# Down-products of a fused two-layer kernel: two pairs at a time, and one group put first at a tile's end

## The chip, the cores and the metric

The kernel runs on one core of one Trainium2 chip. The metric is device time in microseconds (us) for one execution; it is the median of three runs. A core has several engines that each work through their own queue of instructions and meet only at semaphores: TensorE (PE) multiplies matrices, VectorE (DVE) and ScalarE (ACT) work element by element, GpSimd (POOL) does so too and issues some transfers, and SyncE (SP) issues the other transfers.

## The reference

Three steps follow one another on 8192 rows of 192 features.

```python
w = exp(weight - max); w = w / (sum(w) + 1e-9)          # 8 heads x 7 taps
x = causal 7-tap convolution of x along the sequence with w of the feature's head
h = x @ w_in1;   g = h / (1 + exp(-1.702 * h));   x = g @ w_out1      # 192 -> 2048 -> 192
h = x @ w_in2
P = a0 + a1*h + a2*h**2 + a3*h**3
Q = 1 + |b0|*|h| + |b1|*h**2
out = (P / (Q + 1e-6)) @ w_out2                                       # 2048 -> 192
```

All of it is in float32. "Layer 1" is the first pair of products with its gate, "layer 2" the second pair with the ratio P/Q.

## The kernel before

The rows are cut into 16 tiles of 512. The 2048 inner features are cut into 16 blocks of 128, and two blocks make a pair, so a tile has 8 pairs and each layer has 128 pairs in all. The program is one long sequence of steps `n = 8*i + s`, with `s` from 0 to 7, and every engine has its own `step` function. In step `n` TensorE does four things, in this order:

- the up-products (192 to 256 features) of layer 1, pair `n`, and of layer 2, pair `n - 10` (lines 329 to 332), in three float32r parts that use all 128 rows of the array;
- their remainders (line 356), which use 64 rows of the array each, so that one of layer 1 and one of layer 2 can run side by side. After them `h` is ready for ScalarE;
- the down-products of 64 output columns (`down_b`, line 382), into the bank `acc_b`. They are plain float32, in which one product of the program is two matmuls in the trace. The one of layer 2 (pair `n - 12`) and the one of layer 1 (pair `n - 1`) lie in two column halves of the array and run side by side;
- the down-products of 128 output columns: first layer 2's in plain float32 into `acc_a2` (line 362), and then layer 1's (`down_a_parts`, lines 375 to 377), three float32r parts for each of the pair's two blocks. The third part reads `g_low`, and each block's three wait for `g_low` of that block.

`g_low` is what float32r leaves of `g`. For pairs 10 and later it comes from two transfers for each block: SP copies `g` to `g_low` (line 299) as soon as the gate (ACT, line 615) is done, and when the copy has landed POOL issues a transfer that adds the negated high part to it (line 967). For pairs 0 to 9 VectorE computes it (line 849).

ScalarE computes for layer 2 a line (598), a square (609) and an absolute value (611), then layer 1's gate (615) and its negated high part (617), then two squares (638, 639) and the seed of a reciprocal (644). VectorE finishes the ratio in six operations (808, 810, 811, 832, 836, 846), and fits the convolution of the next tile (740) into steps 1 to 4. The gate for pair `n` overwrites the buffer of pair `n - 2`, so ScalarE waits in line 615 until TensorE has used that.

A tile of layer 1 is complete in step `s = 0` of the next tile (`S_X2`), when pair 7 has its down-products. There ScalarE takes the high part of `acc_a1` (line 625), and VectorE takes `acc_b` apart (800, 802) and the low part of `acc_a1` (839); the result is layer 2's input. In steps `n >= 128` only layer 2 is left ("the tail").

The order on every engine is the order in which the code is written; no planner is at work.

Of the kernel before, what the change touches and what calls it, by code (L numbers as in the profile page):

```python
# [13 lines left out]
P = 128  # L14
# [19 lines left out]
S_ACC2 = 3  # L34
# [19 lines left out]
def build_program(nc, x, weight, w_in1, w_out1, w_in2, w_out2, coef_a, coef_b, out):  # L54
# [37 lines left out]
    with ctx:  # L92
# [14 lines left out]
        for l, n in ((L1, "1"), (L2, "2")):  # L107
            l.up_a_hi = sb("up_a_hi" + n, [P, FF], F32R)
            l.up_a_lo = sb("up_a_lo" + n, [P, FF], F32R)
            l.up_b_hi = sb("up_b_hi" + n, [P, FF], F32R)  # L110
            l.x_a_hi = sb("x_a_hi" + n, [P, 2, NT], F32R)
            l.x_a_lo = sb("x_a_lo" + n, [P, 2, NT], F32R)
            l.x_b = sb("x_b" + n, [P, 2, NT], F32R)

            l.g = sb("g" + n, [P, 2, 2, NT])
            l.h = pb("h" + n, [P, 2, NT])
            l.acc_a = pb("acc_a" + n, [P, NT])


# [67 lines left out]
        h1_ready = sem("h1_ready"); g1_ready = sem("g1_ready"); g1_used = sem("g1_used")  # L187
# [5 lines left out]
        acc2_b_done = sem("acc2_b_done")  # L193
        y_last = sem("y_last")
        acc1_b_done = sem("acc1_b_done"); x2_b_hi_done = sem("x2_b_hi_done")
# [5 lines left out]
        g2_ready = sem("g2_ready"); g2_used = sem("g2_used")  # L201
# [10 lines left out]
        def last(duo):  # L212
            return duo == TOTAL - 1

# [107 lines left out]
        def _(pe):  # L322
# [35 lines left out]
            def down_a(d, slot):  # L358

                for k in range(2):  # L360
                    f = 2 * d + k
                    done = mm(L2.acc_a[:], L2.down[:, f, 0:P], L2.g[:, slot, k, :], start=f == 0, stop=f == STEPS - 1)  # L362
                return done
# [66 lines left out]
            def downs(i, s, v1, v2):  # L430
                e1, e2, slot1, slot2 = v1 % DUOS, v2 % DUOS, v1 % 2, v2 % 2
                if live(v1):
                    if v1 < DUOS and e1 % 2 == 0:
                        pe.wait_ge(down1_loaded[e1 // 2], 32)
                        pe.wait_ge(d1_hi, e1 // 2 + 1)
                        pe.wait_ge(d1_nlo, e1 // 2 + 1)
                    if e1 == 0:
                        wait(pe, x2_lo_done, 2 * i - 1)
                    pe.wait_ge(g1_ready, v1 + 1)
                if live(v2):  # L440
                    if v2 == 0:
                        pe.wait_ge(down2_loaded, 16 * CHUNKS)
                    if e2 == 0:
                        wait(pe, acc2_b_read, 2 * (v2 // DUOS))
                    if not last(v2):
                        pe.wait_ge(g2_ready, v2 + 1)
                for k in range(2):
                    if live(v2):
                        if last(v2):
                            pe.wait_ge(last_g2, k + 1)  # L450
                        done = down_b(L2, e2, slot2, k)
                        if e2 == DUOS - 1 and k == 1:
                            done.then_inc(acc2_b_done, 1)
                    if live(v1):
                        unit = down_b_apart if v1 < DUOS else down_b
                        done = unit(L1, e1, slot1, k)
                        if e1 == DUOS - 1 and k == 1:
                            done.then_inc(acc1_b_done, 1)
                if live(v2):
                    if e2 == 0:  # L460
                        wait(pe, acc2_a_read, v2 // DUOS)
                    down_a(e2, slot2).then_inc(g2_used, 1)
                if live(v1):
                    if e1 == 0:
                        wait(pe, x2_hi_done, i)
                        wait(pe, x2_lo_done, 2 * i)
                    down_a_parts(v1, slot1).then_inc(g1_used, 1)

            def step(i, s, p):
                n = i * DUOS + s  # L470
                u, v1, v2 = n - LAG_UP2, n - LAG_DOWN1, n - LAG_DOWN2
# [49 lines left out]
                downs(i, s, v1, v2)  # L521
                if last(v2 + 1):
# [17 lines left out]
        def _(act):  # L540
# [59 lines left out]
            def step(i, s, p):  # L600
# [11 lines left out]
                if live(n):  # L612
                    act.wait_ge(h1_ready, n + 1)
                    wait(act, g1_used, n - 1)
                    fn(L1.g[:, n % 2, :, :], L1.h[:], ACT.Gelu_apprx_sigmoid).then_inc(g1_ready, 1)  # L615
                    act.wait_ge(g1_ready, n + 1)
                    fn(g_nhi[:, n % 2, :, :], L1.g[:, n % 2, :, :], ACT.Copy, scale=-1.0).then_inc(g1_nhi_ready, 1)  # L617
                if s == S_ACC2 and 0 <= i - 2 < TILES - 1:
                    act.wait_ge(acc2_b_done, i - 1)
                    wait(act, y_transposed, 2 * (i - 2))  # L620
                    y_b_half(0)
# [25 lines left out]
                if ending and n == END:  # L647
                    act.wait_ge(acc2_b_done, TILES)
# [3 lines left out]
                if s == S_ACC2 and 0 <= i - 2 < TILES - 1:  # L652
                    y_b_half(1)
                    act.wait_ge(g2_used, DUOS * (i - 1))
                    fn(y_a[:], L2.acc_a[:], ACT.Copy).then_inc(acc2_a_read, 1)
# [56 lines left out]
        def _(dve):  # L712
# [73 lines left out]
            def step(i, s, p, conv, at):  # L786
                n = i * DUOS + s
                u, v, t = n - LAG_UP2, n - LAG_RATIO, i - 1
                h = h2_banks(n)[:]
                if s == S_X2 and tile_live(t):  # L790
                    dve.wait_ge(acc1_b_done, t + 1)
# [12 lines left out]
                if live(u):  # L804
                    tu, sk = t1[u % 2], sq[u % 2]
                    dve.wait_ge(t1_ready, u + 1)
                    dve.wait_ge(h2_read, u + 1)
                    tt(tu, tu, h, ALU.mult).then_inc(t2_ready, 1)  # L808
                    dve.wait_ge(t2_ready, u + 1)
                    stt(tu, tu, par[:, 1:2], h, ALU.add, ALU.mult).then_inc(t3_ready, 1)  # L810
                    stt(sk, ab, 1.0 + 1e-6, sk, ALU.add, ALU.add).then_inc(q_ready, 1)  # L811
                if live(v):
                    zv, gv, s2 = z_of(v), L2.g[:, v % 2, :, :], sq[v % 2]
                if last(v):

                    dve.wait_ge(s2_ready, v)
                    dve.wait_ge(seed_ready, v + 1)
                    for c in range(2):
                        tt(m[:, c, :], s2[:, c, :], seed[:, c, :], ALU.mult).then_inc(last_m, 1)
                    dve.wait_ge(z1_ready, v + 1)  # L820
                    for c in range(2):
                        dve.wait_ge(last_s1, c + 1)
                        stt(zv[:, c, :], s1[:, c, :], scale_c * d1, zv[:, c, :], ALU.add, ALU.mult).then_inc(last_z2, 1)
                    dve.wait_ge(g2_used, v - 1)
                    for c in range(2):
                        dve.wait_ge(last_s2, c + 1)
                        dve.wait_ge(last_z2, c + 1)
                        stt(gv[:, c, :], s2[:, c, :], d2, zv[:, c, :], ALU.add, ALU.mult).then_inc(last_g2, 1)
                elif live(v):
                    dve.wait_ge(s1_ready, v + 1)  # L830
                    dve.wait_ge(z1_ready, v + 1)
                    stt(zv, s1, scale_c * d1, zv, ALU.add, ALU.mult).then_inc(z2_ready, 1)  # L832
                    dve.wait_ge(s2_ready, v + 1)
                    dve.wait_ge(z2_ready, v + 1)
                    wait(dve, g2_used, v - 1)
                    stt(gv, s2, d2, zv, ALU.add, ALU.mult).then_inc(g2_ready, 1)  # L836
                if s == S_X2 and tile_live(t):
                    dve.wait_ge(x2_hi_done, t + 1)
                    tt(L2.x_a_lo[:, 1 - p, :], L1.acc_a[:], L2.x_a_hi[:, 1 - p, :].bitcast(F32), ALU.subtract)\  # L839
                        .then_inc(x2_lo_done, 1)  # L840
                if live(u):
                    dve.wait_ge(seed_ready, u + 1)
                    dve.wait_ge(t3_ready, u + 1)
                    if alone(n + 1):
                        dve.wait_ge(g2_ready, u)
                    stt(z_of(u), tu, par[:, 0:1], seed, ALU.add, ALU.mult).then_inc(z1_ready, 1)  # L846
# [6 lines left out]
                if n == END:  # L853
                    dve.wait_ge(g2_used, TOTAL)
                    dve.wait_ge(y_transposed, 2 * (TILES - 1))
                    nc.vector.tensor_copy(y_a[:], L2.acc_a[:]).then_inc(acc2_a_read, 1)  # L856
# [147 lines left out]
```

## Time and profile before

| | |
|---|---|
| median of 3 runs | 1317.78 us (1317.74 to 1318.6) |
| the profiled execution | 1320.08 us, its span 1318.3 us |
| PE busy | 1279.1 us (97% of the span) |
| DVE busy | 1126.2 us (85%) |
| ACT busy | 1093.1 us (83%) |
| POOL busy | 533.4 us (40%) |
| mean granted clock of TensorE | 0.993 |

"Busy" counts the time in which at least one instruction of the engine ran. Matmuls overlap in the trace, since one starts before the last has drained. So the distance from start to start is what a matmul costs. Line numbers are those of the kernel before. "PEld" is the loading of weights, which lies beside the matmuls. In square brackets stands the idle time ahead of an instruction and what ended it.

### The profile page before, as it was taken

Reading aid. Unit: us, or ns where it says so; the run is one execution under the profiler, and the core shown is the slowest. Engines: PE = TensorE matmul, PEld = TensorE weight load, DVE = VectorE, ACT = ScalarE, POOL = GpSimd, SP = SyncE. Lnnn points to the kernel's source line nnn. Section 1 sums busy time; section 2 is a strip of 40 time slices with the busy share of each in tenths; the row PEclk is TensorE's granted clock in tenths of the full one; section 3 lists DMA queues with packets and bytes.
Section 4 is the critical chain, followed back from the end, with each engine's and each line's share of the span. In section 5 each row is a group of like instructions: output and inputs, shape, how many; then the busy total and the mean of one; then the engine's idle time right before and its main releaser. Section 6 shows DMA issues by size and latency. Waiting matters only on the chain. (4 is left out here: it accounts for less than half of the span.)

```text
span 1318.3 us, 15217 instructions
## 1 busy us (share of the span) xinstructions
PE 1279.1 (97%) x5072; PEld 747.0 (57%) x5072; DVE 1126.2 (85%) x1233; ACT 1093.1 (83%) x1250; POOL 533.4 (40%) x383
## 2 busy tenths in 40 slices
PE   6999999999999999999999999999999999999786
PEld 3556556565665656556565665655556565565432
DVE  6668998989888898988989898898989889777886
ACT  6568898888888888888888888888888888888674
POOL 2414444344443444444444443444434444444221
PEclk9999999999999999999999999999999999999898
DMA  7234445545455554544545454454544555454000
GB/s 183 85 76 114 114 113 132 124 120 136 110 125 117 129 126 115 136 110 124 124 122 134 107 140 113 124 124 109 139 113 124 123 125 116 108 131 105 13 0 24
DMA packets 107822, 148.60 MB, mean 113 GB/s; under 512 B 20961, under 2 KB 45281, under 8 KB 107745
## 3 DMA queue, kind: packets, MB, share of 16 engines
q0 software_dynamic: 33984, 61.88, 27.5%
q1 hardware_dynamic: 73284, 85.75, 19.4%
q8 instruction: 40, 0.66, 0.2%
q14 instruction: 37, 0.30, 0.1%
q10 hardware_dynamic: 477, 0.01, 0.0%
HBM read 13.64 MB, written 6.29 MB: 15 GB/s over the span
## 5 line engine op out<-in xcount | busy, mean ns | idle before, releaser
L961 POOL TENSOR_TENSOR work<-work 128x1024 f32<-128x1024 f32 x127 | 305.1, 2402 | 538.2 <-ACT work L611 491.2
L967 POOL DMA_DIRECT2D g_low<-g_nhi x236 | 207.8, 1015 | 189.8 <-DMA g_low<-g 183.5
L382 PE MATMUL acc_b<-g,down 128*64 128x512 f32 x512 | 248.7, 608 | 11.5 <-DVE g L836 11.4
L362 PE MATMUL acc_a<-g,down 128*128 128x512 f32 x512 | 255.1, 621 | 0.0
L808 DVE TENSOR_TENSOR work<-work,h 128x1024 f32<-128x1024 f32 x128 | 156.3, 1221 | 112.3 <-ACT work L611 110.8
L382 PE MATMUL acc_b<-g,down_b 128*64 128x512 f32 x480 | 231.7, 605 | 0.0
L598 ACT ACTIVATE work<-h,par 128x1024 f32<-128x1024 f32 x128 | 142.5, 1113 | 97.7 <-PE h L356 93.2
L329 PE MATMUL h<-x_a_hi,up_a_hi 128*128 128x512 f32 x510 | 206.8, 406 | 11.1 <-DVE x_a_lo L839 5.5
L331 PE MATMUL h<-x_a_hi,up_a_lo 128*128 128x512 f32 x510 | 199.9, 392 | 0.0
L330 PE MATMUL h<-x_a_lo,up_a_hi 128*128 128x512 f32 x510 | 199.9, 392 | 0.0
L332 PE MATMUL h<-x_b,up_b_hi 128*128 128x512 f32 x510 | 199.6, 391 | 0.0
L638 ACT ACTIVATE work<-work 128x1024 f32<-128x1024 f32 x127 | 134.8, 1062 | 68.0 <-POOL work L961 68.0
L362 PEld LDWEIGHTS acc_a<-g,down 128*128 128x128 f32 x512 | 87.4, 190 | 166.4 <-issue 166.4
L810 DVE SCALAR_TENSOR_TENSOR work<-work,par,h 128x1024 f32<-128x1024 f32 x128 | 164.0, 1281 | 4.5
L811 DVE SCALAR_TENSOR_TENSOR work<-work 128x1024 f32<-128x1024 f32 x128 | 156.2, 1220 | 0.0
L836 DVE SCALAR_TENSOR_TENSOR g<-work 128x1024 f32<-128x1024 f32 x117 | 143.4, 1226 | 11.0 <-issue 0.5
L375 PE MATMUL acc_a<-g_nhi,down_nhi 128*128 128x512 f32 x256 | 150.0, 586 | 2.4 <-DVE g_low L849 1.7
L846 DVE SCALAR_TENSOR_TENSOR work<-work,par 128x1024 f32<-128x1024 f32 x117 | 149.7, 1279 | 1.1 <-ACT work L644 1.1
L615 ACT ACTIVATE g<-h 128x1024 f32<-128x1024 f32 x128 | 132.5, 1035 | 12.8 <-PE h L356 12.8
L832 DVE SCALAR_TENSOR_TENSOR work<-work 128x1024 f32<-128x1024 f32 x117 | 142.7, 1220 | 0.0
L617 ACT ACTIVATE g_nhi<-g 128x1024 fp32r<-128x1024 f32 x128 | 135.9, 1062 | 4.0
L382 PEld LDWEIGHTS acc_b<-g,down 128*64 128x64 f32 x512 | 59.8, 136 | 133.2 <-issue 119.5
(131 smaller groups left out, 1946.7 us busy)
## 6 DMA issues: line engine op xcount, KB each, us to landing
g_low<-g SPq DMA_DIRECT2D x236, 256.0 KB, 2.4
g_low<-g_nhi POOLq DMA_DIRECT2D x236, 256.0 KB, 3.8
out<-y_out SPq DMA_DIRECT2D x15, 384.0 KB, 3.0
x_in<-in_x SPq DMA_DIRECT2D x16, 256.0 KB, 3.1
x_in<-in_x SPq DMA_DIRECT2D x32, 64.0 KB, 2.7
work<-in_moe_w_in SPq DMA_DIRECT2D x8, 256.0 KB, 4.4
work<-in_moe_w_in SPq DMA_DIRECT2D x16, 128.0 KB, 4.6
x_b<-x_hb SPq DMA_DIRECT2D x30, 64.0 KB, 2.1
```

The source lines that it names most:

```text
L329: mm(h, l.up_a_hi[:, cols], l.x_a_hi[:, p, :], start=True, stop=False)
L330: mm(h, l.up_a_hi[:, cols], l.x_a_lo[:, p, :], start=False, stop=False)
L331: mm(h, l.up_a_lo[:, cols], l.x_a_hi[:, p, :], start=False, stop=False)
L332: mm(h, l.up_b_hi[:, cols], l.x_b[:, p, :], start=False, stop=False)
L362: done = mm(L2.acc_a[:], L2.down[:, f, 0:P], L2.g[:, slot, k, :], start=f == 0, stop=f == STEPS - 1)
L375: mm(acc, down_nhi[:, f, :], g_nhi[:, slot, k, :], start=f == 0, stop=False)
L382: return mm(acc_b[l.acc_row:l.acc_row + DB, :], l.down_b[:, f, :], l.g[:, slot, k, :], start=f == 0, stop=f == STEPS - 1)
L808: tt(tu, tu, h, ALU.mult).then_inc(t2_ready, 1)
L810: stt(tu, tu, par[:, 1:2], h, ALU.add, ALU.mult).then_inc(t3_ready, 1)
L811: stt(sk, ab, 1.0 + 1e-6, sk, ALU.add, ALU.add).then_inc(q_ready, 1)
L961: tt(m, sq[v % 2], seed, ALU.mult).then_inc(m_ready, 1)
L967: pool.dma_start(g_low[:, n % 2, k, :], g_nhi[:, n % 2, k, :], accum_op=ALU.add)\
```

## The change

The 64-column products are done in even steps only, for two pairs of each layer. The 128-column products of layer 2 are done in odd steps only, for two pairs. The 128-column ones of layer 1 stay one pair a step. In step `s = 0` they come ahead of the 64-column ones, right behind the remainder. Layer 2's `g` gets three buffers where it had two, semaphores are split for the two kinds of use, VectorE takes `acc_b` apart at the end of its step and no longer at the start, and the bank copies for the output are moved by a step.

```diff
-S_ACC2 = 3
+S_ACC2 = 4
...
+        L1.g = sb("g1", [P, 2, 2, NT])
+        L2.g = sb("g2", [P, 3, 2, NT])
...
+        def downs2_a(n):
+            if n >= TOTAL + 2:
+                pairs = [n - LAG_DOWN2]
+            else:
+                pairs = [n - LAG_DOWN2 - 1, n - LAG_DOWN2] if n % 2 else []
+            return [v for v in pairs if live(v)]
+
+        def downs2_b(n):
+            if n == TOTAL + 2:
+                pairs = [n - LAG_DOWN2 - 2, n - LAG_DOWN2 - 1, n - LAG_DOWN2]
+            elif n > TOTAL + 2:
+                pairs = [n - LAG_DOWN2]
+            else:
+                pairs = [n - LAG_DOWN2 - 2, n - LAG_DOWN2 - 1] if n % 2 == 0 else []
+            return [v for v in pairs if live(v)]
+
+        def downs1_b(n):
+            return [v for v in (n - LAG_DOWN1 - 1, n - LAG_DOWN1) if live(v) and n % 2 == 0]
...
-                downs(i, s, v1, v2)
+                if s == S_X2 and live(n - 1):
+                    downs_a(n)
+                    downs_b(n)
+                else:
+                    downs_b(n)
+                    downs_a(n)
...
 # ScalarE, ahead of the gate (line 615)
                     wait(act, g1_used, n - 1)
+                    wait(act, g1_b_used, n - 1)
...
 # VectorE, ahead of g of layer 2 (line 836)
-                    wait(dve, g2_used, v - 1)
+                    wait(dve, g2_a_used, v - 2)
+                    wait(dve, g2_b_used, v - 2)
```

In the rows below, which are in the order of the built program, `acc_b` and `acc_a1`, `acc_a2` are the banks of the sums, `down2`, `down_b1` and `down_nhi` are weights, and `g1_low_2` is the semaphore of `g_low`, buffer 1, first block.

TensorE, step `s = 0` of a tile, before: from the last remainder to layer 1's 128-column products.

```order
L356 MATMUL h2<-x_b2,up_b_lo 128x512
L382 MATMUL acc_b<-g2,down2 64x512 [waits g2_ready,g1_ready]
L382 MATMUL acc_b<-g1,down_b1 64x512
L382 MATMUL acc_b<-g2,down2 64x512
L382 MATMUL acc_b<-g1,down_b1 64x512
L362 MATMUL acc_a2<-g2,down2 128x512 x2
L375 MATMUL acc_a1<-g_nhi,down_nhi 128x512 [waits g1_low_2]
```

The same place now.

```order
L378 MATMUL h2<-x_b2,up_b_lo 128x512
L397 MATMUL acc_a1<-g_nhi,down_nhi 128x512 [waits g1_low_2]
L398 MATMUL acc_a1<-g_nhi,down_nlo 128x512
L399 MATMUL acc_a1<-g_low,down_hi 128x512
L397 MATMUL acc_a1<-g_nhi,down_nhi 128x512 [waits g1_low_3]
L398 MATMUL acc_a1<-g_nhi,down_nlo 128x512
L399 MATMUL acc_a1<-g_low,down_hi 128x512
L404 MATMUL acc_b<-g2,down2 64x512 [waits g2_ready,g1_ready]
```

The two waits for `g_low` stood behind four 64-column rows and two 128-column ones; now nothing stands between them and the remainder.

TensorE, an odd step, now: from the last remainder on. Before, an odd step had the same rows as the first block.

```order
L378 MATMUL h2<-x_b2,up_b_lo 128x512
L384 MATMUL acc_a2<-g2,down2 128x512 [waits g2_ready]
L384 MATMUL acc_a2<-g2,down2 128x512
L384 MATMUL acc_a2<-g2,down2 128x512 [waits g2_ready]
L384 MATMUL acc_a2<-g2,down2 128x512
L397 MATMUL acc_a1<-g_nhi,down_nhi 128x512 [waits g1_low_0]
```

No 64-column row is left in it, and layer 2 has the 128-column rows of two pairs.

## Rows read from the trace of the kernel before

**Rows 1.** First part of the page: busy time, share, instructions.

```profile
PE 1279.1 (97%) x5072; PEld 747.0 (57%) x5072; DVE 1126.2 (85%) x1233; ACT 1093.1 (83%) x1250; POOL 533.4 (40%) x383
```

**Rows 2.** Busy time by stretch: length, each engine, PE's granted clock, DMA share, GB/s.

```profile
300.00:1200.00 900.00, 899.30 (x3674) 533.66 (x3671) 789.38 (x846) 781.53 (x882) 388.13 (x280) 1.00 0.51 122
54.80:58.20 3.40, 3.40 (x9) 2.74 (x10) 0.85 (x2) 2.75 (x4) 2.41 (x2) 0.51 0.30 77
88.30:91.40 3.10, 2.54 (x9) 1.08 (x7) 2.70 (x5) 3.07 (x5) 0.92 (x1) 1.00 0.57 97
```

**Rows 3.** Timeline of PE, steps 31 and 32: start, length, instruction.

```profile
279.09 0.73 PE L356 MATMUL h<-x_b,up_b_lo 64*128 64x512 f32 x4
...
288.60 0.39 PE L332 MATMUL h<-x_b,up_b_hi 128*128 128x512 f32 x1
288.92 0.73 PE L356 MATMUL h<-x_b,up_b_lo 64*128 64x512 f32 x4
289.58 0.64 PE L382 MATMUL acc_b<-g,down 128*64 128x512 f32 x1
...
291.45 1.99 PE L362 MATMUL acc_a<-g,down 128*128 128x512 f32 x4
...
293.50 0.39 PE L376 MATMUL acc_a<-g_nhi,down_nlo 128*128 128x512 f32 x1
...
294.42 0.39 PE L377 MATMUL acc_a<-g_low,down_hi 128*128 128x512 f32 x1
```

**Rows 4.** Line 967 in 286.5 to 287.4 us: count, first and last start, landing.

```profile
L967 POOL DMA_DIRECT2D g_low<-g_nhi x2: 865/1022/1179, 286.6 to 287.2; - x2
  DMA g_low<-g: 1.2, 1
DMA to landing us min/median/max: 3.3/3.8/4.3
```

**Rows 5.** Waits in 300 to 1200 us: total, times, longest.

```profile
POOL g_low L967 <- DMA g_low<-g: 127.5, 93, 3.5
PEld acc_a L375 <- DMA g_low<-g_nhi: 2.2, 7, 0.7
```

**Rows 6.** Timeline of PE in step 9, where layer 1 is alone.

```profile
70.84 1.93 PE L382 MATMUL acc_b<-g,down_b 128*64 128x512 f32 x4
72.70 0.50 PE L375 MATMUL acc_a<-g_nhi,down_nhi 128*128 128x512 f32 x1
73.04 0.39 PE L376 MATMUL acc_a<-g_nhi,down_nlo 128*128 128x512 f32 x1
```

**Rows 7.** Timelines of ACT and DVE over one plain step, 704 to 714 us.

```profile
704.39 1.11 ACT L598 ACTIVATE work<-h,par 128x1024 f32<-128x1024 f32 x1 [0.97 <-PE h L356]
713.84 1.11 ACT L598 ACTIVATE work<-h,par 128x1024 f32<-128x1024 f32 x1
707.43 1.22 DVE L808 TENSOR_TENSOR work<-work,h 128x1024 f32<-128x1024 f32 x1
712.33 1.23 DVE L836 SCALAR_TENSOR_TENSOR g<-work 128x1024 f32<-128x1024 f32 x1
```

**Rows 8.** Timeline of ACT in step 32: the gate, and the start of step 33.

```profile
292.54 1.04 ACT L615 ACTIVATE g<-h 128x1024 f32<-128x1024 f32 x1
299.54 1.11 ACT L598 ACTIVATE work<-h,par 128x1024 f32<-128x1024 f32 x1 [0.82 <-PE h L356]
```

**Rows 9.** Timeline of PE at the start: waits in steps 7, 11 and 12.

```profile
54.78 0.77 PE L375 MATMUL acc_a<-g_nhi,down_nhi 128*128 128x512 f32 x1 [1.65 <-DVE g_low L849]
90.63 0.50 PE L375 MATMUL acc_a<-g_nhi,down_nhi 128*128 128x512 f32 x1 [0.56 <-DMA g_low<-g_nhi]
96.72 0.61 PE L382 MATMUL acc_b<-g,down 128*64 128x512 f32 x1 [0.80 <-DVE g L836]
```

**Rows 10.** Timelines at the start of the tail: ACT, then PE.

```profile
1221.87 0.60 ACT L625 ACTIVATE x_a_hi<-acc_a 128x512 fp32r<-128x512 f32 x1 [4.11 <-PE acc_a L377]
1227.69 0.77 PE L329 MATMUL h<-x_a_hi,up_a_hi 128*128 128x512 f32 x1 [5.53 <-DVE x_a_lo L839]
```

More of the change, by code:

```diff
@@ L356, in up_rest, with down_a @@
                 return mm(banks[:, k, :], up_b_lo[rows, f * P:(f + 1) * P], l.x_b[rows, p, :], start=False, stop=True)
[L358 removed]
+            def down_a(v):
                 for k in range(2):
[L361 to L362 removed]
+                    f = 2 * (v % DUOS) + k
+                    done = mm(L2.acc_a[:], L2.down[:, f, 0:P], L2.g[:, v % 3, k, :], start=f == 0, stop=f == STEPS - 1)
                 return done
@@ L428, in up_alone, with downs_b @@
                 up_rest(L2, banks, d, p, 1).then_inc(h2_ready, 1)
-            def downs(i, s, v1, v2):
-                e1, e2, slot1, slot2 = v1 % DUOS, v2 % DUOS, v1 % 2, v2 % 2
+            def downs_b(n):
+                duos1, duos2 = downs1_b(n), downs2_b(n)
+                for at in range(max(len(duos1), len(duos2))):
+                    v1 = duos1[at] if at < len(duos1) else -1
+                    v2 = duos2[at] if at < len(duos2) else -1
+                    if live(v1):
+                        e1 = v1 % DUOS
+                        if v1 < DUOS and e1 % 2 == 0:
+                            pe.wait_ge(down1_loaded[e1 // 2], 32)
+                        if e1 == 0:
+                            wait(pe, x2_lo_done, 2 * (v1 // DUOS))
+                        pe.wait_ge(g1_ready, v1 + 1)
+                    if live(v2):
+                        e2 = v2 % DUOS
+                        if v2 == 0:
+                            pe.wait_ge(down2_loaded, 16 * CHUNKS)
+                        if e2 == 0:
+                            wait(pe, acc2_b_read, 2 * (v2 // DUOS))
+                        if not last(v2):
+                            pe.wait_ge(g2_ready, v2 + 1)
+                    for k in range(2):
+                        if live(v2):
+                            if last(v2):
+                                pe.wait_ge(last_g2, k + 1)
+                            done2 = down_b(L2, e2, v2 % 3, k)
+                        if live(v1):
+                            unit = down_b_apart if v1 < DUOS else down_b
+                            done1 = unit(L1, e1, v1 % 2, k)
+                    if live(v2):
+                        done2.then_inc(g2_b_used, 1)
+                    if live(v1):
+                        done1.then_inc(g1_b_used, 1)
@@ new lines, in downs_a @@
+            def downs_a(n):
+                v1 = n - LAG_DOWN1
+                for v2 in downs2_a(n):
+                    if v2 == 0:
+                        pe.wait_ge(down2_loaded, 16 * CHUNKS)
+                    if v2 % DUOS == 0:
+                        wait(pe, acc2_a_read, v2 // DUOS)
+                    if last(v2):
+                        pe.wait_ge(last_g2, 2)
+                    else:
+                        pe.wait_ge(g2_ready, v2 + 1)
+                    down_a(v2).then_inc(g2_a_used, 1)
@@ L437, in downs @@
                     if e1 == 0:
[L438 to L467, printed above, removed]
+                        wait(pe, x2_hi_done, v1 // DUOS)
+                        wait(pe, x2_lo_done, 2 * (v1 // DUOS) - 1)
+                    down_a_parts(v1, v1 % 2).then_inc(g1_used, 1)
             def step(i, s, p):
                 n = i * DUOS + s
-                u, v1, v2 = n - LAG_UP2, n - LAG_DOWN1, n - LAG_DOWN2
+                u = n - LAG_UP2
                 d2, p2 = u % DUOS, u // DUOS % 2
@@ L520, in step @@
                     up_alone(n + 1)
-                downs(i, s, v1, v2)
-                if last(v2 + 1):
+                if s == S_X2 and live(n - 1):
+                    downs_a(n)
+                    downs_b(n)
+                else:
+                    downs_b(n)
+                    downs_a(n)
+                if last(n - LAG_DOWN2 + 1):
                     for _ in range(3):
@@ new lines, in step @@
+                if live(v):
+                    zv, gv, s2 = z_of(v), L2.g[:, v % 3, :, :], sq[v % 2]
+                if last(v):
+                    dve.wait_ge(s2_ready, v)
+                    dve.wait_ge(seed_ready, v + 1)
+                    for c in range(2):
+                        tt(m[:, c, :], s2[:, c, :], seed[:, c, :], ALU.mult).then_inc(last_m, 1)
+                    dve.wait_ge(z1_ready, v + 1)
+                    for c in range(2):
+                        dve.wait_ge(last_s1, c + 1)
+                        stt(zv[:, c, :], s1[:, c, :], scale_c * d1, zv[:, c, :], ALU.add, ALU.mult).then_inc(last_z2, 1)
+                    dve.wait_ge(g2_a_used, v - 2)
+                    dve.wait_ge(g2_b_used, v - 2)
+                    for c in range(2):
+                        dve.wait_ge(last_s2, c + 1)
+                        dve.wait_ge(last_z2, c + 1)
+                        stt(gv[:, c, :], s2[:, c, :], d2, zv[:, c, :], ALU.add, ALU.mult).then_inc(last_g2, 1)
+                elif live(v):
+                    dve.wait_ge(s1_ready, v + 1)
+                    dve.wait_ge(z1_ready, v + 1)
+                    stt(zv, s1, scale_c * d1, zv, ALU.add, ALU.mult).then_inc(z2_ready, 1)
+                    dve.wait_ge(s2_ready, v + 1)
+                    dve.wait_ge(z2_ready, v + 1)
+                    wait(dve, g2_a_used, v - 2)
+                    wait(dve, g2_b_used, v - 2)
+                    stt(gv, s2, d2, zv, ALU.add, ALU.mult).then_inc(g2_ready, 1)
@@ L792, in step @@
+                if s == S_X2 and tile_live(t):
+                    dve.wait_ge(g1_b_used, DUOS * i)
                     wait(dve, h2_ready, DUOS * (t - 1))
@@ L837, in step @@
[L837 to L846, printed above, removed]
```

70 lines of the change are left out of this document (27 added, 43 removed).

## Prediction, made before the change was run

> **What bounds the kernel now.** I read the page's busy times first, then busy time by stretch, the list of waits, and last the timelines of single steps. TensorE is busy 97% of the span [rows 1]. In the 900 us from 300 to 1200 it is busy 899.3, at a granted clock of 1.00, while VectorE has 789 and ScalarE 782 [rows 2]. So in the body of the program whatever TensorE does less of is gained, and whatever it waits for is lost; nothing is hidden there.
>
> What TensorE spends beyond its columns is seen from start to start. Four float32r matmuls lie 0.92 us apart (293.50 to 294.42) [rows 3], 0.23 us each. In step 9 four 64-column matmuls one behind the other take 70.84 to 72.70, 1.86 us, and the first 128-column matmul behind them takes 0.34 us (72.70 to 73.04) [rows 6], that is 0.11 us more than 0.23. In step 32 four float32 matmuls and one float32r take 291.45 to 293.50, 2.05 us [rows 3]; less 0.23 and less the same 0.11 this is 1.71 us, 0.427 each. The 64-column section of that step, four side-by-side pairs of matmuls, takes 289.58 to 291.45, 1.87 us [rows 3], which is 1.71 and 0.16 more. So a visit to the 64-column layout costs 0.155 us (mean of 0.15 and 0.16) beside its work, and each return to 128 columns 0.11 us, wherever one comes from. The last full-height matmul ahead of the remainders takes 0.32 us (288.60 to 288.92) and the remainders 0.66 (288.92 to 289.58) [rows 3].
>
> **The change part by part.** *Two pairs at a time.* The number of matmuls does not change. Two steps have before, behind each remainder: 1.87 + (1.71 + 0.11) + 6 x 0.23 = 5.07 us, twice. An even step has now 8 x 0.427 + 0.155 + 0.11 + 1.38 = 5.06 us, an odd one 8 x 0.427 + 0.11 + 1.38 = 4.91 us. One visit of 0.155 us is gone in two steps. The return of 0.11 us is not: the odd step needs it after the remainder, the even one after the 64 columns. Odd steps with both layers are 13 to 127, 58 of them: 58 x 0.155 = 9.0 us less. No row shows float32 128-column matmuls right behind a remainder. If they cost nothing extra the odd steps would gain 0.11 more, 15.4 us in all; if that entry costs 0.09 more than I think, as the step into the remainder does (0.32 less 0.23), 3.8 us. I take 9.0, by the nearest row.
>
> The trace prices each switch apart and finds 0.09 to 0.155 us [rows 3, 6]. The Trainium skill (TensorEngine Tiling (Array Packing), Key Properties) says that changing the tiling mode drains TensorE, and does not say what a drain costs. Read as one equal price for every switch it would be the 0.66 us of the remainders less their two serial 0.23 us, 0.20, plus the entry 0.11, which is the third rival below.
>
> *Layer 1's 128-column products right behind the remainder in step 0.* This is the largest term. TensorE must there wait for `g_low` of the pair before. In step 31 the remainder starts at 279.09; POOL issues the two transfers at 286.6 and 287.2, and they land after 3.3 and 4.3 us [rows 3, 4]: the first block at 289.9, the second at 291.5 (the first lands first, since both go through one queue). Before, TensorE came to them at 291.45 + 1.82 = 293.3, long after. Now step 31 is shorter by 0.16, the remainder of step 32 starts at 288.76, and TensorE asks for the first block at 289.42. It starts at 289.95, is through at 290.75 (0.34 + 0.23 + 0.23), asks for the second block, gets it at 291.55 and is through at 292.35. Without waits it would be at 289.42 + 1.49 = 290.91. That is 1.44 us of standing still. The transfers can't come sooner, because they hang on the gate, which hangs on `h` of step 31, and both shift together with TensorE. The case arises in steps 16, 24, ... 120, 14 times: step 8 has `g_low` from VectorE, and in step 128 TensorE does two pairs' up-products first. 14 x 1.44 = 20.2 us.
>
> Late transfers come on top. POOL waited for SP's copy 1.2 us in the step shown [rows 4], and 93 times for 127.5 us, at most 3.5, in the long stretch [rows 5]: 127.5 - 93 x 1.2 = 15.9 us, 0.17 us a pair. Before, a margin of 3 us swallowed this almost wholly (2.2 us in 7 waits [rows 5]). Now it counts in full in step 0: 14 x 0.17 = 2.4 us. Bounds for the stall: 14 us if a landing is seen 0.4 us sooner than the rows say, 32 us if every wait is followed by a slow restart as long as the 0.34 us one.
>
> The order in step 0 also adds a switch: into 128 columns after the remainder, out again, and in again for the next up-products, 0.11 + 0.09 = 0.20 us, 14 times 2.8 us.
>
> What queues behind the stall: the gate of the same step waits now for the first half of the 64-column products, which ends at 292.35 + 0.09 + 4 x 0.427 = 294.2, where the gate began at 292.54 before [rows 8]. So ScalarE loses 1.7 us. It had 0.82 us of idle time at the end of the step [rows 8], and the step grows by 1.44 + 0.20 us. That covers it with some 0.7 us left. The gate ends at 295.3 and TensorE asks for it at 296.0, when its 64-column products end. I price this at nothing.
>
> *Other engines.* The loop from ScalarE's line (704.39) over VectorE's first operation (707.43) to its g (ends 713.56) to the next line (713.84) takes 9.17 us without waits, in a step of 9.45 [rows 7]. The odd step becomes 9.29, the even one 9.45. It still fits, but closely. Layer 2's products ask for g later than before, so nothing new waits for that.
>
> *The start.* Steps 7 and 11 end when `g_low` comes, at 54.78 and 90.63 [rows 9]. Before, their 64-column products lay ahead of those waits at no cost; now they move to steps 8 and 12, where they count: 4 x 0.23 = 0.9 us and 4 x 0.427 = 1.7 us. In step 12 the wait of 0.80 us for layer 2's first g [rows 9] goes. Odd steps 1, 3, 5, 9 save 0.155 each, 0.6 us. Sum 1.2 us more.
>
> *The tail.* ScalarE waited 4.11 us there for `acc_a1`, and TensorE 5.53 us for the last low part [rows 10]. The first wait is nearly gone, since its products now come 3.6 us sooner (1.87 and 1.71). But VectorE now takes `acc_b` apart last, behind its line 846, so the input is whole only about 0.4 us sooner. I take 0.4 us less; 3.6 would be the most.
>
> **Sum.** -9.0 + 20.2 + 2.4 + 2.8 + 1.2 - 0.4 = 17.2 us more. From the profiled execution's 1320.1 us this makes 1337.3; it lies 2.3 us above the median of the runs, 1317.8, and from there it makes 1335.0 us, 1.3% slower.
>
> **Rivals.**
> 1. *`g_low` is in time, and the change is faster.* If the second block landed by 290.2 (when TensorE would ask), 1.3 us sooner than the rows say, no stall arises. For it: SP's copy could start as soon as the gate is through, and nothing else changes on SP. Against it: the landing and the asking are both tied to `h`, and in step 11, the nearest case, TensorE did wait for both blocks. Time 1335.0 - 22.6 = 1312.4 us. It decides from a landing at 11.1 us behind the remainder's start (it is 12.4).
> 2. *The stall drives ScalarE and VectorE late.* If the gate's delay of 1.7 us isn't swallowed and comes back as a late `h` or g in step 1, each of the 14 tiles loses about 1 us more. For it: the loop of 9.17 us leaves little. Against: idle time of 0.82 us and the longer step. 1335 + 14 = 1349 us.
> 3. *Every switch costs the same.* At 0.20 + 0.11 = 0.31 us a switch, the 58 odd steps gain 18.0 us and not 9.0, and the 14 steps 0 lose 14 x 0.31 = 4.3 and not 2.8. 1327.5 us. Against: the 64-column section's 1.87 us leaves no room for it.
> 4. *The clock falls in every stall.* After the 1.65 us wait at 54.78 [rows 9] TensorE was granted 0.51 for 3.4 us, which is the 1.2 GHz level; that costs 1.7 us each time. In step 11, with two waits for `g_low` much like those I expect, it stayed at 1.00, the 2.4 GHz level, from 88.3 to 91.4 [rows 2]. 14 x 1.7 = 24 us, 1359 us. The Trainium skill (TensorE: Matmul & The Clock Gate, HAM oscillation) tells of a kernel that fell back to the slow clock at every tile's wait for a transfer. By that rule this change would pay here; by the row of step 11 it doesn't.
> 5. *The pairing gains nothing*, because entering float32 work straight from the remainder costs what the 64-column visit did: 1344 us.
>
> **How the numbers follow.** My sum 0.66; rival 1 0.12; rival 2 0.07; rival 3 0.06; rival 4 0.04; rival 5 0.05. About 0.2% (2.6 us) is what a measurement of this kernel can tell from no change. Faster 0.12: rival 1, with a little of rival 3. Same 0.04: a halved stall with the larger gain. Slower 0.84. The range is 1323 to 1349 us: down to a stall of 14 us with the gain of 15 us (1335 - 9 - 6 = 1320, nearly), up to rival 2. Rivals 1 and 4 stay outside.
>
> **What would show it.** In the changed trace the list of waits should have line 397 waiting for the transfers into `g_low` about 28 times, two in each step 0, for some 18 to 24 us together. Plain odd steps should last 9.29 us and plain even ones 9.45 from remainder to remainder, and steps 0 about 11.5. The gate in step 0 should begin 1.7 us later and be put down to TensorE's 64-column products. If line 397 doesn't wait, my main term is wrong and the kernel is faster; if the odd steps are well under 9.2 us, my price of a switch is wrong; if the clock falls below 1.00 in the body, it is rival 4.

## Result and the profile after

| | before | after |
|---|---|---|
| median of 4 runs each, same chip | 1318.19 us (1317.74 to 1318.64) | 1345.57 us (1344.15 to 1351.95) |
| ratio, 95% interval | | 1.0213 [1.0199, 1.0227] |
| profiled execution, its span | 1320.1, 1318.3 us | 1344.15, 1342.1 us |

The change makes the kernel 27.4 us slower; 17.2 us were forecast, which made 1335.0 us. The page of after, against [rows 1]:

```profile
PE 1278.4 (95%) x5072; PEld 751.3 (56%) x5072; DVE 1124.3 (84%) x1233; ACT 1092.2 (81%) x1250; POOL 533.1 (40%) x383
```

No engine has more work: TensorE is busy 0.7 us less, in a span 23.8 us longer. The loss is waiting, above all. The windows of after, against the first of [rows 2]; the second is a step in which a transfer came late:

```profile
300.00:1200.00 900.00, 884.74 (x3619) 528.59 (x3617) 777.93 (x840) 767.59 (x869) 380.54 (x275) 1.00 0.51 121
608.20:611.60 3.40, 2.89 (x9) 1.16 (x9) 2.88 (x3) 0.38 (x1) 2.37 (x1) 0.66 0.06 10
```

TensorE now stands idle 15.3 us of the 900, where it stood 0.7. Its waits in that stretch (total, times, longest), against [rows 5]:

```profile
POOL g_low L1016 <- DMA g_low<-g: 153.9, 91, 6.3
...
PEld acc_a L397 <- DMA g_low<-g_nhi: 27.1, 27, 2.7
ACT g L662 <- PE acc_b L404: 27.0, 11, 5.0
...
PE acc_a L397 <- DMA g_low<-g_nhi: 15.1, 23, 2.3
```

In after, line 397 is line 375 of before, 404 is 382, 378 is 356, 1016 is 967, 662 is the gate (615) and 644 is ScalarE's line (598). The matmul's wait is 15.1 of the 15.3 us: one cause for the whole idle time of the stretch. In the 14 steps 0 from 16 to 120 it occurs two times each, 28 in all, for 18.4 us together. The weight load, which runs ahead, had 2.2 us in 7 waits and has 27.1 in 27.

TensorE's timeline in step 32, against [rows 3]:

```profile
282.86 0.73 PE L378 MATMUL h<-x_b,up_b_lo 64*128 64x512 f32 x4
...
292.52 0.73 PE L378 MATMUL h<-x_b,up_b_lo 64*128 64x512 f32 x4
293.75 0.50 PE L397 MATMUL acc_a<-g_nhi,down_nhi 128*128 128x512 f32 x1 [0.50 <-DMA g_low<-g_nhi]
294.08 0.39 PE L398 MATMUL acc_a<-g_nhi,down_nlo 128*128 128x512 f32 x1
294.31 0.40 PE L399 MATMUL acc_a<-g_low,down_hi 128*128 128x512 f32 x1
295.23 0.50 PE L397 MATMUL acc_a<-g_nhi,down_nhi 128*128 128x512 f32 x1 [0.53 <-DMA g_low<-g_nhi]
...
296.12 0.64 PE L404 MATMUL acc_b<-g,down 128*64 128x512 f32 x1
```

Counted from the remainder of step 31 (282.86), the two blocks start at 10.89 and 12.37 us, and the 64-column products at 13.26. The prediction had 10.86, 12.46 and 13.26 (289.95, 291.55 and 292.35 less 279.09). The landings of line 1016 in that step, against [rows 4]:

```profile
L1016 POOL DMA_DIRECT2D g_low<-g_nhi x2: 867/1026/1184, 290.3 to 290.9; - x2
...
DMA to landing us min/median/max: 3.4/3.8/4.3
```

The next group is ScalarE in steps 32 and 33, against [rows 8], with the one row of before from which the gate's delay is counted behind it:

```profile
293.32 1.11 ACT L644 ACTIVATE work<-h,par 128x1024 f32<-128x1024 f32 x1 [0.75 <-PE h L378]
...
298.22 1.03 ACT L662 ACTIVATE g<-h 128x1024 f32<-128x1024 f32 x1 [1.96 <-PE acc_b L404]
...
304.64 1.11 ACT L644 ACTIVATE work<-h,par 128x1024 f32<-128x1024 f32 x1 [0.54 <-PE h L378]
```

```profile
289.72 1.11 ACT L598 ACTIVATE work<-h,par 128x1024 f32<-128x1024 f32 x1 [0.93 <-PE h L356]
```

The gate stood 2.82 us behind that line (292.54 less 289.72) and stands 4.90 behind it now: 2.1 us later. In step 33 ScalarE still waits 0.54 us for `h`, so it has caught up.

Steps from one remainder to the next, from the starts of line 356 and of line 378 in steps 16 to 119 (medians, us; s is the step within a tile):

| s | 0 | 1 | 2 | 3 | 4 | 5 | 6 | 7 |
|---|---|---|---|---|---|---|---|---|
| before | 9.83 | 9.45 | 9.46 | 9.45 | 9.46 | 9.92 | 9.73 | 9.83 |
| after | 11.33 | 9.32 | 9.46 | 9.32 | 9.46 | 9.79 | 9.71 | 9.66 |

Three steps 0 of after are longer: 64 (14.34 us), 80 (13.01) and 120 (12.03). The spans, cut at the remainders of steps 12 and 127:

| | until step 12 | body | tail | span |
|---|---|---|---|---|
| before | 95.2 | 1109.6 | 113.5 | 1318.3 |
| after | 97.5 | 1126.8 | 117.7 | 1342.1 |
| difference | +2.3 | +17.3 | +4.2 | +23.8 |

The first column is uncertain by some 2 us: experiment 6 has the start of before unchanged and reaches step 12 at 93.2 us, experiment 3 that of after and reaches it at 98.9. The tail has such a scatter too: with that of after unchanged, experiment 7 takes 119.5 us.

The profiled times differ by 24.1 us and the medians by 27.4. The other 3.3 us are which run was profiled: that of before lies 1.9 us above its median, that of after 1.4 below.

### The profile page after: what moved, and what is told of

It reads as the page before. It is cut to its first block, busy times and chain, and to the rows that moved or that the text cites. A ratio compares the mean times of both kernels' runs of the same rounds, so it can differ in the third digit from the quotient of the medians.

```text
span 1342.1 us, 15361 instructions
## 1 busy us (share of the span) xinstructions
PE 1278.4 (95%) x5072; PEld 751.3 (56%) x5072; DVE 1124.3 (84%) x1233; ACT 1092.2 (81%) x1250; POOL 533.1 (40%) x383
## 3 DMA queue, kind: packets, MB, share of 16 engines
q0 software_dynamic: 33984, 61.88, 27.1%
## 4 chain that ended last, share of the span: by engine, by line
PE 70%; DMA 7%; ACT 4%; DVE 3%; issue 3%; POOL 1%; DVEq 0%; POOLq 0%; ACTq 0%
PE acc_b L404 15%; PE acc_a L384 12%; PE h L351 7%; PE h L352 7%; PE h L353 7%; PE h L354 7%; DMA g_low<-g_nhi 5%; PE h L378 5%; PE acc_a L397 4%; PE acc_a L399 3%; PE acc_a L398 3%; DMA g_low<-g 2%; ACT work L657 1%; ACT work L655 1%; DVE g L871 1%
## 5 line engine op out<-in xcount | busy, mean ns | idle before, releaser
L404 PE MATMUL acc_b<-g,down 128*64 128x512 f32 x512 | 238.4, 608 | 15.4 <-DVE g L871 7.9
L384 PE MATMUL acc_a<-g,down 128*128 128x512 f32 x512 | 238.8, 608 | 0.0
L404 PE MATMUL acc_b<-g,down_b 128*64 128x512 f32 x480 | 220.0, 602 | 0.0
L384 PEld LDWEIGHTS acc_a<-g,down 128*128 128x128 f32 x512 | 92.2, 191 | 120.6 <-issue 106.1
L397 PE MATMUL acc_a<-g_nhi,down_nhi 128*128 128x512 f32 x256 | 133.5, 522 | 26.5 <-DMA g_low<-g_nhi 20.4
L404 PEld LDWEIGHTS acc_b<-g,down 128*64 128x64 f32 x512 | 65.2, 138 | 150.7 <-issue 132.9
```

The source lines that it names most:

```text
L384: done = mm(L2.acc_a[:], L2.down[:, f, 0:P], L2.g[:, v % 3, k, :], start=f == 0, stop=f == STEPS - 1)
L397: mm(acc, down_nhi[:, f, :], g_nhi[:, slot, k, :], start=f == 0, stop=False)
L404: return mm(acc_b[l.acc_row:l.acc_row + DB, :], l.down_b[:, f, :], l.g[:, slot, k, :], start=f == 0, stop=f == STEPS - 1)
```

## Experiments

The theory (A) is that step 0 waits for `g_low` because its 128-column products come first, and that pairing by itself gains what was forecast. The rivals are that the later gate or the paired order costs the time, and that the tail does. The first four kernels ran together on one chip with before (1318.18 us, 19 runs), the other four on another with before (1318.04 us, 9 runs). After itself was not run again with them; the medians of before agree within 0.15 us in all three groups.

**1. The 64-column products first again, all else as in after.**

```diff
-                if s == S_X2 and live(n - 1):
-                    downs_a(n)
-                    downs_b(n)
-                else:
-                    downs_b(n)
-                    downs_a(n)
+                downs_b(n)
+                downs_a(n)
```

> The changed kernel with one part undone: in step 0 of a tile the 64-column products stand ahead of layer 1's 128-column ones again. Theory A (TensorE waits in step 0 for the transfers into g_low, and pays one more switch): step 0 falls from 11.32 us to about 9.83 in 14 tiles, 21 us, and the three late transfers of that profile (3.0, 1.7 and 0.7 us) are hidden again, 5 us; 1345.6 becomes about 1320 us. Line 397's waits for the transfers, 20.4 us in the changed kernel, fall under 3 us. Rival B (the cost comes from doing two pairs at a time, through the gate's later start or VectorE's new order): it stays at 1335 us or more.

Measured 1320.55 us (1318.95 to 1322.65), ratio to before 1.0018 [1.0008, 1.0027]. Two lines of order give 25 us of after's loss back. Its list of waits in 300 to 1200:

```profile
PEld acc_a L397 <- DMA g_low<-g_nhi: 5.7, 9, 0.8
...
PE acc_a L397 <- DMA g_low<-g_nhi: 0.5, 2, 0.3
```

Step 0 is back at 9.83 us and the body at 1100.0, which is 9.6 less than before: the gain of the pairing. The start is 1.2 us longer than before and the tail 7.3 longer (120.8), so almost nothing is left of it in the profiled execution, and by the medians the kernel is 0.2% slower than before.

**2. Before, with layer 1's 128-column products first in step 0 and nothing paired.**

```diff
+                first = s == S_X2 and live(v1)
+                if first:
+                    down_a_parts(v1, slot1).then_inc(g1_a_early, 1)
...
-                if live(v1):
+                if live(v1) and not first:
...
-                    dve.wait_ge(acc1_b_done, t + 1)
+                    dve.wait_ge(g1_used, DUOS * i)
...
```

> The kernel before with that part alone: in step 0 layer 1's 128-column products stand first, everything else is as before, one pair a step. Theory A: a step 0 asks for g_low 0.16 us later than in the changed kernel, so it stands still 1.3 us and pays 0.2 us for the switch, 14 times 21 us, and 2 to 5 us for late transfers: about 1342 us, and a wider spread of the runs. Rival B: no more than 1321 us.

Measured 1369.54 us (1365.99 to 1371.56), ratio 1.0383 [1.0364, 1.0403]: slower, as the theory had it, but 27 us beyond the number. Its waits show one part of that (lines 803, 647 and 814 are 800, 644 and 811 of before):

```profile
DVE x_b L803 <- PE acc_b L382: 58.7, 11, 7.5
ACT work L647 <- DVE work L814: 40.4, 12, 5.7
...
PE acc_a L375 <- DMA g_low<-g_nhi: 17.5, 21, 2.4
```

The last row is the stall, as expected, and step 0 has a median of 11.56 us. The first two are new: VectorE here still takes `acc_b` apart at the head of step 0, where that bank is now complete late, and the whole elementwise chain is queued behind it. ScalarE then waits for VectorE, and step 1 grows from 9.45 to 10.41, 13 us in 14 tiles. The other part is late transfers, some 14 us where 2 to 5 were expected: steps 48, 64, 80 and 96 last 14.25 to 14.97 us, each with 3.4 us at a granted clock of 0.50. In after step 1 does not grow (9.32). That the place at which it takes `acc_b` apart, late in the step, is the reason agrees with this and is not shown. This run parts the stall from the pairing, but not cleanly: the late place could not be put into the unpaired order as it is, since there `acc_b` must be free in step 1, and that was not tried.

**3. After, with the banks of the last tile but one read a step earlier in the tail.**

```diff
+                if i == TILES and s == S_ACC2 - 1:
+                    act.wait_ge(g2_b_used, DUOS * (i - 1))
+                    wait(act, y_transposed, 2 * (i - 2))
+                    y_b_half(0)
...
-                if s == S_ACC2 and 0 <= i - 2 < TILES - 1:
+                if i != TILES and s == S_ACC2 and 0 <= i - 2 < TILES - 1:
...
```

> The changed kernel with the banks of the last tile but one read in step 131, as before the change, and not in step 132. Theory A2 (TensorE's 7.5 us wait in the tail for ScalarE's copy of acc_b is what my prediction missed): most of it comes back, 4 to 7.5 us less, about 1340 us. Rival (the tail is bound by the loop of ScalarE and VectorE, and the wait is hidden): within 1 us of the changed kernel.

Measured 1343.6 us (1340.36 to 1346.91), ratio 1.0184 [1.0165, 1.0204]. Against after the median is 2.0 us lower, which the spread of either kernel covers; the trace decides. What it is about is this wait in after's tail, TensorE and then ScalarE:

```profile
1281.09 3.67 PE L404 MATMUL acc_b<-g,down 128*64 128x512 f32 x4 [7.47 <-ACT y_b L635]
```

```profile
1280.28 0.76 ACT L635 ACTIVATE y_b<-acc_b 64x256 f32<-64x256 f32 x2
```

With the edit that wait is gone and the tail takes 114.0 us for 117.7. The wait of 7.47 us is only partly lost time: in after the steps behind it last 6.27 us, here 8.2. The body, which the edit does not touch, took 1132.1 us in this execution, 5.3 more than in after's: steps 16, 64, 80 and 120 last 13.0 to 15.05 us, and each had 3.4 us at a granted clock of 0.50.

**4. Experiments 1 and 3 together.**

> Both of that: 64-column products first in step 0, and the last tile but one's banks read in step 131. What is left of the change is the pairing. Theory A: it saves 0.135 us in each of 58 odd steps, 7.8 us, and loses 1 to 2 us at the start: about 1313 us, 0.4% under the kernel before. Rival B: the pairing itself costs, 1318 us or more.

Measured 1318.69 us (1313.3 to 1319.8), ratio 0.9999 [0.9989, 1.0009]: no change, where 1313 was expected. The body is right (1099.0, 10.6 under before), the tail isn't: 120.1 us, 6.1 more than in experiment 3. Nine of the ten runs took 1317.9 to 1319.8 us and one 1313.3. TensorE and then ScalarE at its start, against [rows 10]:

```profile
1222.53 0.77 PE L351 MATMUL h<-x_a_hi,up_a_hi 128*128 128x512 f32 x1 [8.18 <-issue]
```

```profile
1214.07 0.60 ACT L671 ACTIVATE x_a_hi<-acc_a 128x512 fp32r<-128x512 f32 x1 [4.11 <-PE acc_a L399]
```

In step 128 the 128-column products do belong first: the last input of layer 2 hangs on them, and with them last ScalarE waits 4.11 us as in before. VectorE's part now comes later still, and TensorE waits 8.18 us where it waited 5.53 before and 5.00 in after:

```profile
1246.95 0.77 PE L351 MATMUL h<-x_a_hi,up_a_hi 128*128 128x512 f32 x1 [5.00 <-issue]
```

The longer wait is 3.3 of the 6.1 us. Most of the rest goes with the clock: from 1217.9 us on TensorE was granted 0.50 for 13.7 us, in after from 1244.1 on for 6.8 us and in experiment 3 for 3.4. Whether the longer wait is what kept the clock low was not tested.

**5. After, but VectorE makes the low part of each tile's last pair, with no transfer.**

```diff
-                if live(n) and n >= LAG_UP2:
+                if live(n) and n >= LAG_UP2 and s != DUOS - 1:
...
+                if s == DUOS - 1 and live(n) and n >= LAG_UP2:
+                    dve.wait_ge(g1_nhi_ready, n + 1)
+                    for k in range(2):
+                        tt(g_low[:, n % 2, k, :], L1.g[:, n % 2, k, :], g_nhi[:, n % 2, k, :].bitcast(F32), ALU.add)\
+                            .then_inc(g1_low_dve, 1)
...
```

> The changed kernel, in which VectorE computes g_low of a tile's last pair in step 7 (two subtractions of 128x512), and the two transfers of that pair are gone; the order of TensorE stays, 128 columns first in step 0. Theory A (the transfers are what step 0 waits for): no wait of line 397 for a transfer in steps 0, a step 0 falls from 11.33 to 10.0 us (9.83 of before and 0.2 for the switch), 14 x 1.35 = 19 us and 5 us of late transfers less: about 1322 us. Rival B (the order itself or the gate's later start costs it): step 0 stays above 11 us, 1340 us or more. If VectorE's 1.4 us more in step 7 reach TensorE, up to 14 us of the gain are lost.

Measured 1323.48 us (1322.25 to 1325.54), ratio 1.0046 [1.003, 1.0061]. The order of after is kept in full, and 22 us of the loss go with the transfers. VectorE computes `g_low` of the two blocks in 1.29 us in step 31, and step 7 stays at 9.66 us, so this costs TensorE nothing:

```profile
289.22 1.29 DVE L851 TENSOR_TENSOR g_low<-g,g_nhi 128x512 fp32r<-128x512 f32 x2
```

From step 24 on all steps 0 last 9.97 us, and none is late. So the stall is the transfers alone. The run also prices the order itself, 0.14 us above experiment 1's 9.83, and the net stall. TensorE in step 32 of this kernel (lines 400 and 407 are 397 and 404 of after):

```profile
291.45 0.73 PE L378 MATMUL h<-x_b,up_b_lo 64*128 64x512 f32 x4
292.12 0.50 PE L400 MATMUL acc_a<-g_nhi,down_nhi 128*128 128x512 f32 x1
...
293.71 0.64 PE L407 MATMUL acc_b<-g,down 128*64 128x512 f32 x1
```

The 64-column products start 2.26 us behind the remainder, in after 3.60 (296.12 less 292.52). The difference, 1.34 us, is what the two waits cost there.

**6. Before, with the banks of the last tile but one read a step later.**

```diff
+                if i == TILES and s == S_ACC2 + 1:
+                    act.wait_ge(g2_used, DUOS * (i - 1))
+                    wait(act, y_transposed, 2 * (i - 2))
+                    fn(y_a[:], L2.acc_a[:], ACT.Copy).then_inc(acc2_a_read, 1)
...
+                if i == TILES and s == S_ACC2 + 1:
+                    act.wait_ge(acc2_b_done, i - 1)
+                    y_b_half(0)
+                    y_b_half(1)
...
```

> The kernel before, in which ScalarE reads the banks of the last tile but one in step 132 and not in step 131, as the change has it; nothing else. Theory A2: TensorE waits for acc_b in step 132, the tail grows by 4 to 7.5 us, about 1323 us. Rival (only together with the change's order does it cost): within 1 us of the kernel before.

Measured 1325.19 us (1324.58 to 1326.77), ratio 1.0055 [1.004, 1.007]. This is one piece of the change, put into before, and it alone costs 7.2 us. Its row in the list of waits behind 1200 us:

```profile
PE acc_b L382 <- ACT y_b L589: 8.5, 1, 8.5
```

Its tail takes 120.6 us for 113.5, by this wait and by longer stretches at a granted clock of 0.50 (27.2 us in all for 14.1); the two were not parted.

**7. After, with the 128-column products first in step 4 as well.**

```diff
-                if s == S_X2 and live(n - 1):
+                if s in (S_X2, 4) and live(n - 1):
```

> The changed kernel with the disputed order in step 4 of every tile too (15 steps). Theory A by its numbers: in step 4 no output transposes lie ahead, so TensorE comes 0.34 us sooner than in step 0 and stands still 1.8 us, and 0.2 us go to the switch: 9.46 becomes 11.4 to 11.5 us, 15 x 2.0 = 30 us, and 2 to 5 us for late transfers, about 1377 us. Rival B (the cost belongs to the end of a tile, the hand-over of layer 1's result): step 4 grows by 0.2 us, 1349 us.

Measured 1391.39 us (1391.21 to 1394.38), ratio 1.0563 [1.0547, 1.0579]. A second stall a tile costs 45.8 us more than after. Step 4 goes from 9.46 to a median of 11.43, where 11.4 to 11.5 was expected. In step 36:

```profile
343.52 0.73 PE L378 MATMUL h<-x_b,up_b_lo 64*128 64x512 f32 x4
345.39 0.50 PE L397 MATMUL acc_a<-g_nhi,down_nhi 128*128 128x512 f32 x1 [1.14 <-DMA g_low<-g_nhi]
346.63 0.51 PE L397 MATMUL acc_a<-g_nhi,down_nhi 128*128 128x512 f32 x1 [0.28 <-DMA g_low<-g_nhi]
347.54 0.64 PE L404 MATMUL acc_b<-g,down 128*64 128x512 f32 x1
```

Most of the excess over the number are late steps of 13.3 to 16.2 us, in both kinds of step.

**8. The version that the others point to:** pairs in even steps; 64 columns first, but in step 128 the 128-column ones; banks of the last tile but one read a step earlier; one pair a step up to step 12; VectorE takes `acc_b` apart at the head of step 8.

```diff
+            if n <= LAG_DOWN2:
+                return [v for v in (n - LAG_DOWN1,) if live(v)]
...
-                if s == S_X2 and live(n - 1):
+                if n == TOTAL:
                     downs_a(n)
...
```

> The pairing kept, the rest put where the runs so far say: 64 columns first in steps 0 of the body, layer 1's 128 columns first in step 128 alone, the last tile but one's banks read in step 131, and up to step 12 the 64-column products of layer 1 one pair a step, with VectorE taking acc_b apart at the start of step 8. Theory A: the body as in the run with both parts undone, 1099 us from step 12 to step 127 against 1110 before, the tail 114 us, the start 95 to 96 us: about 1310 us, 0.6% under the kernel before. Rival (the tail's 120 us come from the new order on VectorE): 1316 us.

Measured 1309.63 us (1307.45 to 1314.77), ratio 0.993 [0.9917, 0.9944]: 8.4 us faster than before and 36 faster than after. Its weight loads wait in 300 to 1200 us hardly more than before's did (2.2 us there):

```profile
PEld acc_a L399 <- DMA g_low<-g_nhi: 2.4, 5, 0.8
```

The profiled execution is the slowest of the five, 1314.77 us. Its start (94.7 us) and its body (1099.7) are as expected, its tail is not: 118.6 us for 114, though TensorE waits 5.03 us at its start as in experiment 3. It had 10.2 us at a granted clock of 0.50 there, from 1215.2 on, where experiment 3 had 3.4. So the number was met by the median, and the tail was not in the one execution that can be looked into. Over whole executions the two fastest, 1307.5 us, have a mean clock of 0.997, this one 0.991.

## Why the prediction was right or wrong

The direction and the main step were right: the wait of step 0 at line 397, two in each of 14 tiles. The time was not: 1345.6 us for 1335.0, near the upper end of the stated range, which had been set by rival 2, and rival 2 is not what happened. What each term came to, in the profiled executions:

| term | forecast | measured | from |
|---|---|---|---|
| pairing | -9.0 | -8.7 | body of experiment 1 less before, without step 12 |
| stall and switch in step 0 | 20.2 + 2.8 | 21.0 | 14 x (11.33 - 9.83) |
| late transfers | 2.4 | 5.4 | steps 0 beyond 11.33 |
| start | 1.2 | 1.5 | until step 13 |
| tail | -0.4 | +4.2 | from step 127 |
| sum | 17.2 | 23.8 by the spans | |

The forecast counted step 12 into the start, where a wait of 0.80 us was to go; it got 0.9 us shorter (10.33 to 9.45), so the start is cut behind it here. The measured terms add to 23.4; the other 0.4 are step 16, the only step 0 of the 14 that took 9.45 us before, and 11.44 after.

- *Pairing.* Right in size and place. The steps with both layers were forecast 0.155 us shorter in odd places and came out 0.13 shorter (0.17 in step 7), even ones unchanged; the 57 odd steps from 13 to 125 make 8.5 of the 8.7. Rivals 3 and 5 fall with it: an equal price would have taken 0.31 us from each odd step, no gain would have left them at 9.45.
- *Stall.* Its instants came out within 0.1 us. The size per tile was 1.50 instead of 1.64, and experiment 5 parts it: 1.34 us of stall for 1.44, since the unstalled block is longer than the forecast's (2.26 us to the 64 columns, where 0.66 + 1.49 had been taken), and 0.14 us of switch for 0.20. Both were a little too large, 2 us together.
- *Late transfers.* This term was mis-sized. The forecast spread before's lateness evenly, 0.17 us a pair. It falls on few pairs, and before's trace showed which: of the 14 pairs that step 0 waits for, SP's copies for pairs 47, 63 and 79 landed 2.3, 1.5 and 2.0 us late there, 5.8 us in sum. Here is line 967 of before for pair 63, ahead of step 64; the wait for the copy was 1.2 us in [rows 4]:

```profile
L967 POOL DMA_DIRECT2D g_low<-g_nhi x2: 867/1027/1187, 596.9 to 597.4; - x2
its engine sat idle before it (us, times) until:
  DMA g_low<-g: 2.7, 1
```

  In after the copies for 63 and 79 are late again, by 1.4 and 1.5 us, that for 47 is not, and steps 64, 80 and 120 are the long ones in experiments 3 and 7 as well. Why these are late, no run shows. On top of it came what the prediction knew as rival 4 and treated as all or nothing. Step 64 shows it: POOL waited 2.6 us for SP's copy, TensorE waited longer and then ran at half speed:

```profile
607.49 0.50 PE L397 MATMUL acc_a<-g_nhi,down_nhi 128*128 128x512 f32 x1 [1.91 <-DMA g_low<-g_nhi]
...
608.97 0.55 PE L397 MATMUL acc_a<-g_nhi,down_nhi 128*128 128x512 f32 x1 [0.51 <-DMA g_low<-g_nhi]
...
610.30 1.11 PE L404 MATMUL acc_b<-g,down 128*64 128x512 f32 x1
```

  The granted clock was 0.66 in the window above, and 0.50, the 1.2 GHz level, from 609.3 to 612.7 us. That costs 1.7 us, so step 64 lost 3.0 us for 1.4 of lateness. It is the only step 0 in which the clock fell. Step 80 stayed at 1.00 with more waiting:

```profile
767.37 0.50 PE L397 MATMUL acc_a<-g_nhi,down_nhi 128*128 128x512 f32 x1 [2.28 <-DMA g_low<-g_nhi]
768.75 0.50 PE L397 MATMUL acc_a<-g_nhi,down_nhi 128*128 128x512 f32 x1 [0.41 <-DMA g_low<-g_nhi]
```

  It lost 1.7 us by lateness alone, step 120 0.7 us. So of the 5.4 us some 3.7 are lateness and 1.7 the clock. The Trainium skill (TensorE: Matmul & The Clock Gate, HAM oscillation) tells of a kernel that fell back to the slow clock at each tile's wait for a transfer; its waits are some 3 to 5 us by the page. No wait of step 0 here is that long, and 13 of the 14 steps kept the fast clock, so the prediction took the page too far when it said that by its rule this change would pay. The runs of after lie 7.8 us apart, those of before 3.2 (19 runs). A falling clock in some late steps would do that, and experiment 3's trace has four such steps where after's has one. It is not shown to be all of it: experiment 8 has no such waits in its body, and its runs lie 7.3 us apart.
- *What queues behind the stall.* The gate was 2.1 us later (forecast 1.7) and cost nothing, as forecast: ScalarE's idle time ahead of step 33 shrank from 0.82 to 0.54 us. Rival 2 was not seen in after. Experiment 2 shows what it would look like, by way of VectorE's wait for the late bank.
- *Tail.* This step failed. The forecast looked at the two waits of [rows 10], and was right on them (5.53 us became 5.00, 4.11 became 0.55). It did not follow the other thing that the change moves: the banks of the last tile but one are read in step 132 instead of 131. In 300 to 1200 us nothing waits for them; in the tail TensorE does, 7.47 us at line 404, and its next four matmuls take 3.67 us at the slow clock (0.50). Experiments 3 and 6 show it from both sides, 3.7 us of the tail back and 7.2 us lost. Both hold some of the tail's own scatter.
- *Start.* The number is near (1.5 us for 1.2) in part by luck: with a scatter of some 2 us it says little, and a wait stands in it that the forecast did not have. In step 8 VectorE takes `acc_b` apart late, behind TensorE's delayed 64-column products, and `g_low` of pair 8 is queued behind that on its engine, so that TensorE waits 3.51 us in step 9. TensorE and VectorE there:

```profile
72.70 0.47 PE L397 MATMUL acc_a<-g_nhi,down_nhi 128*128 128x512 f32 x1 [3.51 <-DVE g_low L898]
```

```profile
68.70 0.68 DVE L888 COPY y_a<-acc_b 64x512 f32<-64x512 f32 x1
...
71.33 2.36 DVE L898 TENSOR_TENSOR g_low<-g,g_nhi 128x1024 fp32r<-128x1024 f32 x2
```

  Experiment 8 undoes both that and the paired products of the start, and reaches step 12 at 94.7 us, 2.8 sooner than after; how much belongs to each, and how much to the scatter, was not parted.

Of the 10.2 us between forecast and result the tail is 4.6, the late transfers 3.0, the start 0.3, the pairing 0.3, step 16 0.4, and the stall -2.0; 0.3 lies around the spans, and 3.3 is the choice of the profiled runs.

## What to carry to other kernels

Before moving work to a place right behind a switch of layout, set the instant at which it would ask for its data against the landing in the trace, both counted from the same instruction: here a change made for 0.155 us a visit ran into a wait of 1.3 us a tile that two rows foretold. Price a wait on a transfer by the late landings of those very transfers in the trace of before, not by a mean over all (5.8 us stood there, 2.4 were taken), and allow for one of them to lower TensorE's clock besides. When a step number of one engine is changed for the steady loop, read its effect once more at the first and the last tile, where the engine that it frees has nothing else to do.

## What was not expected of the hardware

- The landings were regular in most steps: 3.4 and 4.3 us behind POOL's issue, ahead of the ordinary step 32 and of the late step 64 alike. What came late there was SP's copy ahead of them, 3.7 and 3.8 us behind its issue for 2.3 and 2.4. The copy for pair 63 was late in all nine kernels here that make it, the one for pair 79 in seven of them (not in experiments 4 and 6).
- Two waits of 0.50 and 0.53 us left TensorE's clock at 1.00, two of 1.91 and 0.51 us were followed by 0.50 for 3.4 us, and two of 2.28 and 0.41 us left it at 1.00 again. In experiment 7 it stayed at 1.00 with 1.14 and 0.28. So the length of the waits alone does not tell whether it falls.
- The added switches in step 0 cost 0.14 us together, where 0.20 had been put together from single ones (9.97 in experiment 5 less 9.83 in experiment 1).
